# Turning the hidden rows of 17 expert tiles by VectorE blocks and a round trip through memory

## The diff under test

For tiles 3 to 19 of this run (all but the first three and the last), VectorE reads the hidden rows from PSUM and transposes them within 32x32 blocks into `hrow`. ScalarE's queue stores them to a tensor in memory, one transfer for each half (256 KB, in runs of 512 B), and fetches them back with four transfers of 128 KB (runs of 1 KB), each into one quarter of the partitions, so that the blocks land in their transposed places in `h2raw`. Relu moves behind the exchange: ScalarE's pass that makes `h2T_hi` applies it, and VectorE's pass, in four parts, makes the remainder from max(h, 0). The fetch is issued at the end of ScalarE's slot, behind the rounding of weights for the next expert. The first three tiles and the last keep TensorE's transposes.

```diff
--- before.py
+++ after.py
@@ -121,6 +121,9 @@
 ROUTE = 15
 RANKS_USED = 8
 QUARTERS = 4
+SQ = 32
+GROUPS = P // SQ
+SENT = HEAD + 1
 KEPT = PAIRS // 2
 POOL_STRIPS = 2
 SUMS_BANK = 1
@@ -174,6 +177,7 @@
 def build(nc, qT, kT, vW, w_gate, w_val, w_out, rms_g, wg2, wg2T, w1, w2, out):
     y_rows = nc.dram_tensor("y_rows", [N, ROW], F32, kind="Internal").ap()
     xT_rows = nc.dram_tensor("xT_rows", [KD, P, N], F32, kind="Internal").ap()
+    h_blocks = nc.dram_tensor("h_blocks", [P, GROUPS, 2, P], F32, kind="Internal").ap()
 
     class Region:
 
@@ -336,7 +340,9 @@
         assert rb.at <= xn_at
         hrow = wr_.take("hrow", F2)
         h2T_hi, h2T_lo = wr_.take("h2T_hi", KF2, P, dt=F32R), wr_.take("h2T_lo", KF2, P, dt=F32R)
+        h2raw = wr_.take("h2raw", GROUPS, 2, P)
         assert wr_.at <= dense_end
+        h_turned = hrow[:].rearrange("p (j g c) -> p j g c", j=2, g=GROUPS)
 
 
 
@@ -357,6 +363,7 @@
         part_in = [sem(f"part_in{i}") for i in range(PARTS)]
         xs_in, o_out = [sem(f"xs_in{u}") for u in range(DEEP)], [sem(f"o_out{u}") for u in range(DEEP)]
 
+        h_out, h_in = [sem(f"h_out{j}") for j in range(2)], sem("h_in")
         blank, consts, tables, qbd_ready = sem("blank"), sem("consts"), sem("tables"), sem("qbd_ready")
         w1_split, w2_split = sem("w1_split"), sem("w2_split")
 
@@ -387,6 +394,13 @@
 
         def job_cols(b):
             return slice(b * BPJ * WIN, (b + 1) * BPJ * WIN)
+
+        def sent(s):
+            return s - SENT + 1
+
+        def half_of_T(t, j):
+
+            return t[:, KD * j:KD * (j + 1), :].rearrange("p k (i t) -> p i k t", i=GROUPS)
 
         def used_tiles(eng):
             return eng.value_load(start_i[0:1, E:E + 1], min_val=LEAST, max_val=SLOTS)
@@ -1018,22 +1032,48 @@
             chunk(NCH - 1, last=True)
 
 
-            def relu_half(s, j):
+            def relu_half(s, j, last=False):
                 act.wait_ge(h_psum, done(2 * s + j + 1))
-                act.wait_ge(hT_psum, done(2 * s + j - 1))
+                if last:
+                    act.wait_ge(hT_psum, done(2 * SENT))
+                    act.wait_ge(h_out[j], 16 * sent(s - 1))
+                else:
+                    act.wait_ge(hT_psum, done(2 * s + j - 1))
                 nc.scalar.activation(hrow[:, j * BANK:(j + 1) * BANK], ps[:, H_BANK + j, :],
                                      ACT.Relu).then_inc(hrow_ready, 1)
 
-            def relu(s):
-                relu_half(s, 0)
-                relu_half(s, 1)
-
-            def hidden_T_hi(s):
+            def relu(s, last=False):
+                relu_half(s, 0, last)
+                relu_half(s, 1, last)
+
+            def hidden_T_hi(s, last=False):
                 for j in range(2):
-                    act.wait_ge(hT_psum, done(2 * s + j + 1))
+                    act.wait_ge(hT_psum, done(2 * (SENT if last else s) + j + 1))
                     act.wait_ge((o_half, o_psum)[j], done(s))
                     nc.scalar.activation(h2T_hi[:, KD * j:KD * (j + 1), :].rearrange("p k t -> p (k t)"),
                                          ps[:, HT_BANK + j, :], ACT.Copy).then_inc(h2T_hi_ready, 1)
+
+            def send_hidden(s):
+
+                for j in range(2):
+                    act.wait_ge(hrow_ready, done(2 * s + j + 1))
+                    act.dma_start(h_blocks[:, :, j, :], h_turned[:, j]).then_inc(h_out[j], 16)
+
+            def fetch_hidden(s):
+
+                for j in range(2):
+                    act.wait_ge(h_out[j], 16 * sent(s))
+                act.wait_ge(h2T_ready, done(2 * s))
+                for group in range(GROUPS):
+                    act.dma_start(h2raw[group * SQ:(group + 1) * SQ].rearrange("f i j c -> f i (j c)"),
+                                  h_blocks[:, group].rearrange("(i f) j c -> f i (j c)", i=GROUPS)).then_inc(h_in, 16)
+
+            def landed_hi(s):
+
+                act.wait_ge(h_in, 16 * GROUPS * sent(s))
+                for j in range(2):
+                    act.wait_ge((o_half, o_psum)[j], done(s))
+                    nc.scalar.activation(half_of_T(h2T_hi, j), h2raw[:, :, j, :].rearrange("p i (k t) -> p i k t", k=KD), ACT.Relu).then_inc(h2T_hi_ready, 1)
 
             def expert_at(s):
 
@@ -1078,17 +1118,26 @@
                     next_ = expert_at(s + 1)
                 if left >= 2:
                     after_next = expert_at(s + 2)
-                hidden_T_hi(s)
+                if isinstance(s, int) and s < SENT:
+                    hidden_T_hi(s)
+                elif left == 0:
+                    hidden_T_hi(s, True)
+                else:
+                    landed_hi(s)
                 if left >= 2:
                     round_for(after_next, 0)
-                if left >= 1:
-                    relu(s + 1)
-                if left >= 2:
+                    send_hidden(s + 1)
                     rows_hi(s + 2, u)
+                if left == 1:
+                    relu(s + 1, True)
                 if left >= 1:
                     round_for(next_, 1)
-
-            with act.Fori(1, (LEAST - 2) // 2) as pair:
+                if left >= 2:
+                    fetch_hidden(s + 1)
+
+            for s in range(HEAD, DEEP):
+                slot_tile(s, s % 2)
+            with act.Fori(DEEP // 2, (LEAST - 2) // 2) as pair:
                 s0 = 2 * pair
                 for u in range(2):
                     slot_tile(s0 + u, u)
@@ -1340,6 +1389,7 @@
                     last.then_inc(h_psum, 1)
 
             def hidden_T(s):
+
                 for j in range(2):
                     pe.wait_ge(hrow_ready, done(2 * s + j + 1))
                     pe.wait_ge(h2T_ready, done(2 * s + j - 1))
@@ -1394,7 +1444,8 @@
                 then = expert_of(s + 1) if left >= 1 else None
                 if left >= 1:
                     first_product(s + 1, (v + 1) % 2, 0, then)
-                    hidden_T(s)
+                    if isinstance(s, int) and s < SENT:
+                        hidden_T(s)
                     first_product(s + 1, (v + 1) % 2, 1, then)
                 if left >= 2:
                     rows_T(s + 2, (v + 2) % DEEP, loads)
@@ -1857,6 +1908,26 @@
                         v.tensor_tensor(half_of(EW_lo, i, e), half_of(EW_raw, i, e), half_of(EW_hi, i, e).bitcast(F32),
                                         ALU.subtract).then_inc(splits[which], 1)
 
+            def turn_hidden(s):
+
+                for j in range(2):
+                    dve.wait_ge(h_psum, done(2 * s + j + 1))
+                    if isinstance(s, int) and s == SENT:
+                        dve.wait_ge(hT_psum, done(2 * SENT))
+                    else:
+                        dve.wait_ge(h_out[j], 16 * sent(s - 1))
+                    v.transpose(h_turned[:, j].rearrange("p g (k t) -> p k g t", k=KD),
+                                ps[:, H_BANK + j, :].rearrange("p (k g f) -> p k g f", k=KD, g=GROUPS)).then_inc(hrow_ready, 1)
+
+            def landed_lo(s):
+
+                dve.wait_ge(h2T_hi_ready, done(2 * s + 2))
+                for i in range(GROUPS):
+                    tokens = slice(i * SQ, (i + 1) * SQ)
+                    last = v.scalar_tensor_tensor(out=h2T_lo[:, :, tokens], in0=h2raw[:, i].rearrange("p j (k t) -> p (j k) t", k=KD),
+                                                  scalar=0.0, in1=h2T_hi[:, :, tokens].bitcast(F32), op0=ALU.max, op1=ALU.subtract)
+                last.then_inc(h2T_ready, 2)
+
             def slot_tile(s, v4, stored, left=2):
 
                 if left >= 1:
@@ -1864,8 +1935,12 @@
                 if left >= 2:
                     after_next = expert_at(s + 2)
                 if left >= 1:
-                    hidden_T_lo(s)
+                    if isinstance(s, int) and s < SENT:
+                        hidden_T_lo(s)
+                    else:
+                        landed_lo(s)
                 if left >= 2:
+                    turn_hidden(s + 1)
                     subtract_for(after_next, 0, (0,))
                     rows_lo(s + 2, v4 % 2)
                     subtract_for(after_next, 0, (1,))
```

## What the kernel has to compute

```python
logits = x @ w_gate                     # x: 2304 x 512, 8 experts
expert_idx = np.argmax(logits, axis=1)
probs = softmax(logits)
for e in range(E):
    mask = expert_idx == e
    xe = x[mask]
    h = np.maximum(xe @ w1[e], 0.0)     # 512 -> 1024
    ye = h @ w2[e]                      # 1024 -> 512
    out[mask] = gate_w[mask, None] * ye # gate_w: the chosen expert's probability
```

## Baseline

| what | value |
|---|---|
| time, median of 3 runs | 801.23 us (800.88 to 801.79) |
| profiled execution | 804.04 us, span 802.1 us |
| PE busy | 791.4 us, 99% of the span |
| DVE / ACT / POOL busy | 442.1 / 297.8 / 228.5 us |
| granted TensorE clock in the stage of the tiles (560 to 780 us) | 1.00 |
| chain that ended last | PE 96%, DMA 2%, issue 1% |
| DMA queue q1 over the span | 75.41 MB, 27.4% of 16 engines |
| ACT, two rounding passes for one half of an expert's weights | 3.72 us |

### Profiler output for the unedited kernel

The page is one execution under the profiler, slowest core; times in us unless marked ns, Lnnn a source line. Parts: engine busy times, 40 slices in busy tenths (PEclk is TensorE's granted clock), DMA queues, the critical chain, the costliest instruction groups (busy, mean ns, idle before and its releaser), DMA issues.

```text
span 802.1 us, 13796 instructions
## 1 busy us (share of the span) xinstructions
PE 791.4 (99%) x4500; PEld 679.7 (85%) x4501; DVE 442.1 (55%) x871; ACT 297.8 (37%) x640; POOL 228.5 (28%) x234
## 2 busy tenths in 40 slices
PE   8999999999999999999999999999999999999996
PEld 7999999988888888888888899988888888887885
DVE  7998535736554476534665378717135535554352
ACT  7998833121131211212121213435344543543431
POOL 5585999026000360004300000053811111111110
PEclk9999999999999999999999999999999999999998
DMA  7998970020000300002000031344444544664100
GB/s 238 302 315 275 316 273 1 1 92 1 1 0 1 106 0 1 1 0 92 1 1 0 1 115 44 112 155 150 152 165 165 216 156 139 252 239 151 56 15 26
DMA packets 42168, 86.79 MB, mean 108 GB/s; under 512 B 6462, under 2 KB 14910, under 8 KB 41600
## 3 DMA queue, kind: packets, MB, share of 16 engines
q1 hardware_dynamic: 35600, 75.41, 27.4%
q0 software_dynamic: 3360, 10.40, 3.8%
q10 hardware_dynamic: 3152, 0.26, 0.3%
HBM read 72.54 MB, written 14.30 MB: 108 GB/s over the span
## 4 chain that ended last, share of the span: by engine, by line
PE 96%; DMA 2%; issue 1%; SPq 0%; DVE 0%; POOL 0%; ACT 0%; POOLq 0%; ACTq 0%; DVEq 0%
PE ps L1194 28%; PE ps L1196 28%; PE ps L1195 28%; PE ps L1127 3%; PE ps L1348 2%; PE ps L1162 2%; PE ps L1147 2%; DMA kt<-kT 1%; PE ps L1266 1%; PE ps L1121 1%; DMA qraw<-qT 0%; DMA out<-osb,sidx 0%; PE ps L1376 0%; PE ps L1370 0%; POOL qbd L614 0%
## 5 line engine op out<-in xcount | busy, mean ns | idle before, releaser
L1194 PE MATMUL ps<-xn_hi,GV_hi 128*128 128x512 f32 (+1 forms) x384 | 144.7, 377 | 0.0
L1196 PE MATMUL ps<-xn_hi,GV_lo 128*128 128x512 f32 (+1 forms) x384 | 144.3, 376 | 0.0
L1195 PE MATMUL ps<-xn_lo,GV_hi 128*128 128x512 f32 (+1 forms) x384 | 144.2, 376 | 0.0
L1594 DVE TENSOR_TENSOR ps<-silu,ps 128x512 f32<-128x512 f32 (+1 forms) x60 | 38.7, 645 | 114.7 <-PE ps L1196 112.9
L1623 DVE CUSTOM_DVE_ANT_0 ps<-ysb,wrb 128x512 f32<-128x512 f32 x120 | 88.8, 740 | 15.4 <-ACT ysb L931 1.6
L920 ACT ACTIVATE silu<-ps 128x512 f32<-128x512 f32 (+1 forms) x60 | 33.3, 555 | 165.5 <-PE ps L1196 140.7
L926 ACT ACTIVATE h_hi<-ps 128x512 fp32r<-128x512 f32 (+1 forms) x60 | 33.3, 555 | 159.2 <-DVE ps L1594 159.2
L1196 PE MATMUL ps<-Wo_hi,h_lo 128*128 128x512 f32 x216 | 84.5, 391 | 0.0
L1195 PE MATMUL ps<-Wo_lo,h_hi 128*128 128x512 f32 x216 | 84.4, 391 | 0.0
L1194 PE MATMUL ps<-Wo_hi,h_hi 128*128 128x512 f32 x216 | 84.2, 390 | 0.0
L1195 PEld LDWEIGHTS ps<-xn_lo,GV_hi 128*128 128x128 f32 x384 | 72.1, 188 | 11.7
(11 more groups left out here) (192 smaller groups left out, 1503.9 us busy)
## 6 DMA issues: line engine op xcount, KB each, us to landing
EW_raw<-w SPq DMA_DIRECT2D x32, 1024.0 KB, 7.3
vt<-vW SPq DMA_DIRECT2D x16, 512.0 KB, 5.6
kt<-kT SPq DMA_DIRECT2D x47, 96.0 KB, 5.4
qraw<-qT SPq DMA_DIRECT2D x15, 288.0 KB, 5.9
xT_rows<-xo SPq DMA_DIRECT2D x12, 288.0 KB, 6.1
raw_out<-w_out SPq DMA_DIRECT2D x3, 1024.0 KB, 7.7
xraw<-xT_rows SPq DMA_DIRECT2D x3, 1024.0 KB, 7.2
y_rows<-ysb SPq DMA_DIRECT2D x3, 1024.0 KB, 5.0
```

Of the source, the lines that this page charges most:

```text
L1194: nc.tensor.matmul(out, a_hi, b_hi, start=start, stop=False)
L1195: nc.tensor.matmul(out, a_hi, b_lo, start=False, stop=False)
L1196: return nc.tensor.matmul(out, a_lo, b_hi, start=False, stop=stop)
L1594: nc.vector.tensor_tensor(hid, sil, hid, ALU.mult).then_inc(h_ready, 1)
```

## On the chip

Run time went up by 5.3%.

The change made the kernel slower: 846.36 us (838.21 to 849.07) against 801.19, a ratio of 1.053 with a 95% interval of 1.0493 to 1.0568. The profiled execution took 847.37 us. Later comparisons are ratios as well, because the kernel before took 803.2 or 803.3 us in those runs.

What follows compares the result with a forecast made beforehand. TensorE was taken to bound the expert stage. From 801.2 us, at most 17.5 us saved on transposes and 21.6 us of added stall summed to +4 us: 805 us, with a range of 784 to 832.

Steps and rivals of the forecast that it cites:

- The direction: Whether the changed kernel is faster or slower: chances faster 0.43, same 0.05, slower 0.52.
- the mechanism: In the expert stage, store and fetch beside the weight loads come too late, stalling TensorE 21.6 us in all.
- the deadline: Second product needing the turned tile: 11.85 us of room after the first product's second half ends, where row transposes start.
- The gain: On TensorE in the expert stage: eight transposes, 1.03 us, taken out of 17 tiles, at most 17.5 us.
- estimated at 0.65 us: VectorE's turn of a tile, taken as half of the 1.29 us for two passes of this size.
- The stall: TensorE's wait ahead of second products: 6 x 3.6 = 21.6 us, on six tiles that a weight-load pair meets.
- One pair: First-product weight loads, two at a time, released when an expert's last tile ends its first product and its store starts.
- the 3.6: Lateness in us per affected tile: two transfers of 6.2 make 15.4 us, against 11.85 us of room.
- The count of six: Tiles met by a first-product weight pair released as the store starts: six, each stalling 3.6 us.
- 6.2 under load and 4 alone: Fetch time in us: 6.2 beside weight loads, like the gather of a tile's rows; 4 estimated without them.
- On the others none: Tiles of the exchange that no such weight-load pair meets: no stall of TensorE.

## Afterwards

### Why the prediction was wrong

The prediction was 805 us with a range of 784 to 832; the kernel took 846.36. The direction, to which it gave little more than even odds (0.52), and the mechanism were right: stores and fetches beside the weight loads come too late. The size was not, nor was the account of which loads they meet.

**The main cause.** A store and a fetch that waits for it stand in a row between VectorE's turn and the second product, and both run beside the loads of expert weights; together they miss the deadline, TensorE waits, and after the long waits its clock is lower. With both transfers left out, but with turn and passes kept, the kernel took 0.979 of the time before. With the transfers it took 1.053. Of the 7.4 points between, 5.2 went when the weight loads were cut to an eighth, 4.7 when the fetch no longer waited for the store, and 7.3 with both cut. The two don't add: weight traffic makes each transfer long, and the row makes both lengths count.

**The gain was sized right.** The prediction gave at most 17.5 us for eight transposes less on each of 17 tiles. Without the exchange the gain was 2.1%, 16.8 us of 801.2. TensorE did bound the stage, and one of the two passes of VectorE's turn, estimated at 0.65 us, took 0.71.

**The stall was mis-sized: this is the step that failed.** It was put at 6 tiles x 3.6 us = 21.6 us, from two transfers of 6.2 us each, with one pair of weight loads on each of the six tiles. The trace has 45.3 us of TensorE's idle time ahead of second products, in eight waits. Its assumptions were wrong in four places:

- One pair was counted for each tile, issued as its store starts; a second pair, issued just ahead of the fetch, was left out. A store did meet a pair on six tiles. On three of them no pair was issued in the 11 us ahead of the fetch; they waited 1.52, 4.86 and 5.06 us, 3.8 in the mean, near the 3.6. On the other three the next pair was issued 0.75 to 3.5 us ahead of the fetch, and they waited 9.28, 11.57 and 8.19 us, 29.0 of the 45.3. On one of these the store took 5.6 us and the fetch 9.6 us for its last part alone.
- The count of six came out by luck. The prediction took the pairs that the end of a tile's first product releases. In the trace ten of the twelve pairs go out about 0.1 us after VectorE has split the weights of the expert before, and five of the six that met a store were second-product pairs; first-product pairs met the three fetches.
- The fetch was taken as one transfer. Its four parts are issued in a row by ScalarE, and on that tile it took 11.1 us from first issue to landing, 1.5 us of which went by before the fourth part was issued. The prediction had 6.2 under load and 4 alone; with small weight loads it was still 5.7 us on the tile looked at.
- "On the others none" was too kind. Two tiles whose store met no pair waited 3.28 and 1.57 us, the second of them with no load near it. With weight loads cut to an eighth, there were nine waits of up to 2.7 us, and the kernel stood 2.2 points above the one without an exchange. This rest went when the fetch no longer waited for the store (0.9798 of the time before), with the same traffic and the same issues; so it belongs to store and fetch standing in a row.

**The clock was left out of the sum.** TensorE's busy time for the same matmuls was 791.1 us with the exchange and 774.5 without: 16.6 us more. The granted clock over the stage was 0.91 in place of 1.00. After one wait of 9.28 us, matmuls started 0.43 us apart in place of 0.23, at the lower level of 1.2 GHz. TensorE was busy for 27.7 us of the stage's stretches at that level; at 2.4 GHz this work would take half, so I estimate 13.9 of the 16.6 us for the clock. The balance of the profiled executions is then 44.6 us of idle and 16.6 us of longer matmuls, 61.2 us, against the 17.8 us by which the span shrinks from 802.1 to 784.3 without the exchange.

**What stays open.** Cutting the fetch loose also freed ScalarE's in-order queue from its wait for the store, and the fetch then read other memory than the store had just written; how much of the 4.7 points is the queue, how much the memory and how much the store's own time was not separated. Why a store of 64 KB lands behind the loads issued ahead of it, almost as late as one of 256 KB, is not shown. Nor is it known whether smaller weight loads, issued at other times, would make room for the exchange.

### What to carry to other kernels

Moving work off a bound engine into a memory round trip pays only if the whole row, of issue, store, fetch and passes, fits in one period with the transfers timed beside the heaviest traffic of that stretch; look up in the waits of the loading queue what released those loads last, and not in the program alone, since of several conditions only the last one counts. Count a long wait of the matrix engine twice: once as idle time, and once as slow matmuls after it, where the granted clock behind it shows them. Before building such an exchange, time a version without the transfers and one whose fetch has no store to wait for: the first shows what can be won, the second whether the row or the traffic eats it.

### What was not expected of the hardware

With the exchange cut to a quarter, stores of 64 KB took 4.3 to 6.8 us on six tiles where they were issued behind a pair of 1 MB weight loads, 5.8 in the mean, against 1.6 us at best. Stores of 256 KB took 5.0 to 8.4 us there, 6.5 in the mean, against 2.4 at best. Every one of these twelve landed only after the pair's second load, the small ones 0.2 to 0.5 us behind it: beside large loads, making a transfer four times smaller made it hardly earlier.
